# Attention's middle tiles written out, and a prologue in another order

## The edit

The loops over tiles 1 to 4 on the four compute engines become Python loops, so that every tile is written out with constants for its waits. In the prologue ScalarE runs a small exponential first, takes each table once for both halves, and does the first arctangent with the first sines; VectorE squares the second half itself; `phases` of batch 0 and of batch 1 and the first transposes come ahead of `factors` of batch 0 and `near` and `onward` of batch 1. SyncE's loop stays.

```diff
@@ gpsimd, scalar, vector, tensor: the tile loop @@
-            with act.Fori(1, TILES - 1) as i:
-                tile(i, True, False)
+            for i in range(1, TILES - 1):
+                tile(i, True, True)
@@ scalar: def step @@
                     turned_q(i, g)
                     turned_k(i, g)
+                if static and n == 0:
+                    steps_out(0, 0)
+                    decays(0, 1)
@@ scalar: prologue @@
-            act.wait_ge(s["zeroed"], 8)
+            act.wait_ge(s["zeroed"], 4)
+            nc.scalar.activation(sine[:, 0:1], tiny[0:1, :], ACT.Exp)
             squares(0, 0)
             absolute(0, 0)
-            squares(0, 1)
+            magnitude(0, 0)
+            act.wait_ge(a_in[1], 32)
             absolute(0, 1)
-            magnitude(0, 0)
             magnitude(0, 1)
             logs(0, 0)
+            logs(0, 1)
             seed_turn(0, 0)
-            angle(0, 0)
-            logs(0, 1)
             seed_turn(0, 1)
             decays(0, 0)
+            nc.scalar.activation(sine[:, 1:2], tiny[0:1, :], ACT.Sin)
+            angle(0, 0)
+            rounded(0, 0)
+            cos_sin(0, 0)
             onward_out(0, 0)
-            rounded(0, 0)
-            steps_out(0, 0)
-            cos_sin(0, 0)
-            decays(0, 1)
@@ vector: new function @@
+            def self_squares(hf):
+                wait(dve, a_in[hf], 32)
+                nc.vector.tensor_tensor(part(seed, hf), part(are, hf), part(are, hf), ALU.mult).then_inc(s["self_squared"], 1)
+                nc.vector.tensor_tensor(part(ratio, hf), part(aim, hf), part(aim, hf), ALU.mult).then_inc(s["self_squared"], 1)
@@ vector: prologue @@
-            dve.wait_ge(s["cst_in"], 48)
-            dve.wait_ge(s["zeroed"], 8)
-            nc.vector.tensor_copy(tri_r[:], mats[:, C_TRI, :]).then_inc(s["tri_ok"], 1)
             square_sum(0, 0)
-            flips(0, 0)
+            self_squares(1)
             square_sum(0, 1)
             denominator(0, 0)
             cap(0, 0)
             denominator(0, 1)
             cap(0, 1)
-            flips(0, 1)
+            dve.wait_ge(s["cst_in"], 48)
+            dve.wait_ge(s["zeroed"], 8)
+            flips(0, 0)
             log_ratio(0, 0)
             log_decay(0, 0)
+            nc.vector.tensor_copy(tri_r[:], mats[:, C_TRI, :]).then_inc(s["tri_ok"], 1)
+            flips(0, 1)
             exact_den(0, 0)
@@ tensor: def step @@
                     turned(i, g, "q")
                     turned(i, g, "k")
+                if static and n == 0:
+                    factors(0, 0)
+                    near(0, 1)
+                    onward(0, 1)
@@ tensor: prologue @@
-            pe.wait_ge(s["tri_ok"], 1)
             near(0, 0)
             onward(0, 0)
+            pe.wait_ge(s["tri_ok"], 1)
             phases(0, 0)
-            factors(0, 0)
-            near(0, 1)
-            onward(0, 1)
             phases(0, 1)
```

More of the change, by code:

```diff
@@ L140, in attention @@
         xT = sb("xT", [P, 2, DM])
-        mark = sb("mark", [1, 1])
+        mark, sine = sb("mark", [1, 1]), sb("sine", [1, 2])
         tiny, quarter, soft, big = (sb(n, [P, 1]) for n in ("tiny", "quarter", "soft", "big"))
@@ L150, in attention @@
                  "q_turned k_turned q_ev k_ev q2b_ok scored masked kv_ok m_ok t_ok s_ok y_ok y_out "
-                 "xt_ok xt_out lg_ok lg_out y_st0 y_st1 tri_ok").split()
+                 "xt_ok xt_out lg_ok lg_out y_st0 y_st1 tri_ok self_squared").split()
         s = {n: sem(n) for n in names}
@@ L315, in _ @@
             tile(0, True)
-            with pool.Fori(1, TILES - 1) as i:
-                tile(i, False)
+            for i in range(1, TILES - 1):
+                tile(i, True)
             tile(TILES - 1, True)
@@ L502, in square_sum @@
             def square_sum(t, hf):
-                wait(dve, s["squared"], t * 4 + (hf * 2 + 2))
+                if not isinstance(t, int) or t:
+                    wait(dve, s["squared"], t * 4 + hf * 2)
+                elif hf == 0:
+                    wait(dve, s["squared"], 2)
+                else:
+                    wait(dve, s["self_squared"], 2)
                 nc.vector.tensor_tensor(part(seed, hf), part(seed, hf), part(ratio, hf), ALU.add).then_inc(s["summed"], 1)
+            def self_squares(hf):
+                wait(dve, a_in[hf], 32)
+                nc.vector.tensor_tensor(part(seed, hf), part(are, hf), part(are, hf), ALU.mult).then_inc(s["self_squared"], 1)
+                nc.vector.tensor_tensor(part(ratio, hf), part(aim, hf), part(aim, hf), ALU.mult).then_inc(s["self_squared"], 1)
             def denominator(t, hf):
@@ L719, in _ @@
             tile(0, True, True)
-            with dve.Fori(1, TILES - 1) as i:
-                tile(i, True, False)
+            for i in range(1, TILES - 1):
+                tile(i, True, True)
             tile(TILES - 1, False, True)
@@ L871, in _ @@
             tile(0, True, True)
-            with pe.Fori(1, TILES - 1) as i:
-                tile(i, True, False)
+            for i in range(1, TILES - 1):
+                tile(i, True, True)
             tile(TILES - 1, False, True)
```

## The computation

```python
B, H, S, D = 4, 8, 768, 48
mag = np.sqrt(a_re * a_re + a_im * a_im)
scale = np.minimum(mag, 0.999) / (mag + 1e-06)
a_re_n, a_im_n = (a_re * scale, a_im * scale)
for t in range(S):
    ar, ai = (a_re_n[:, :, t, :, None], a_im_n[:, :, t, :, None])
    new_re = ar * S_re - ai * S_im
    new_im = ar * S_im + ai * S_re
    kv = np.einsum('bhd,bhe->bhde', k[:, :, t], v[:, :, t])
    S_re, S_im = (new_re + kv, new_im)
    y[:, :, t] = np.einsum('bhd,bhde->bhe', q[:, :, t], S_re)
# then: mixture of experts (384 -> 1024 -> 384, 8 experts), then
# h = max(x @ w1, x @ w2, x @ w3); out = h @ w_out
```

## Baseline

| | before |
|---|---|
| median of 3 runs | 1165.55 us |
| profiled execution, its own time | 1163.2 us |
| its span | 1161.4 us |
| granted TensorE clock, mean | 0.891 |
| TensorE, VectorE, ScalarE, GpSimd busy | 1005.5, 650.8, 566.1, 208.2 us |
| first 50 us: TensorE, VectorE, ScalarE busy | 14.92, 21.21, 30.86 us |
| 200 to 275 us (in the loop): the same | 60.53, 61.12, 55.29 us |
| instructions in the trace | 27825 |

### Its profile

One profiled execution on the slowest core, in us unless ns is written; L12 is line 12 of the kernel. 1 busy time (PEld: TensorE's weight loads), 2 busy tenths in 40 slices (PEclk: granted clock), 3 DMA queues, 4 the chain that ended last, 5 costly groups with the idle time before them and its releaser, 6 DMA issues. The chain is left out here.

```text
span 1161.4 us, 27825 instructions
## 1 busy us (share of the span) xinstructions
PE 1005.5 (87%) x10408; PEld 868.8 (75%) x10409; DVE 650.8 (56%) x1370; ACT 566.1 (49%) x911; POOL 208.2 (18%) x193
## 2 busy tenths in 40 slices
PE   0688787787887788747999999999989999999997
PEld 0466665665666566737999999999968888888886
DVE  4478887887787888853565555655552112221210
ACT  7577676767785776312445545544442222222221
POOL 2222121212121212122111110000002222222222
PEclk9668778877887888857999999999989999999999
DMA  9304241433242311084213303311000000000000
GB/s 185 67 15 97 64 97 37 97 82 66 49 97 51 84 37 43 24 302 144 98 54 129 129 21 122 109 41 69 1 1 14 15 28 1 28 1 28 14 14 28
DMA packets 172057, 74.94 MB, mean 65 GB/s; under 512 B 152864, under 2 KB 165280, under 8 KB 171936
## 3 DMA queue, kind: packets, MB, share of 16 engines
q1 hardware_dynamic: 165408, 59.15, 20.2%
q0 software_dynamic: 3072, 9.44, 2.5%
q10 hardware_dynamic: 3456, 4.72, 1.1%
HBM read 63.86 MB, written 9.44 MB: 63 GB/s over the span
## 5 line engine op out<-in xcount | busy, mean ns | idle before, releaser
L1173 PE MATMUL B<-xT,W 128*128 x1488 | 173.8, 278 | 1.2 <-ACT xT L979 1.2
L1173 PEld LDWEIGHTS B<-xT,W 128*128 128x128 f32 x1488 | 171.5, 194 | 1.8 <-issue 1.8
L1102 DVE TENSOR_TENSOR W2l<-W,W2h 128x768 fp32r<-128x768 f32 x124 | 113.2, 955 | 38.0 <-ACT W2h L999 37.5
L1358 PE MATMUL L<-zT,high 128*128 128x512 f32 x324 | 127.5, 394 | 1.8 <-DVE zT_low L1317 1.8
L1358 PE MATMUL L<-zT_low,high 128*128 128x512 f32 x324 | 127.4, 393 | 0.0
L1358 PE MATMUL L<-zT,low 128*128 128x512 f32 x324 | 127.3, 393 | 0.0
L999 ACT ACTIVATE W2h<-W 128x768 fp32r x124 | 104.5, 846 | 34.5 <-PE B L1191 31.7
L299 POOL TENSOR_TENSOR qn<-qe,trig 128x384 f32<-128x384 f32 x48 | 61.1, 1273 | 265.3 <-ACT trig L371 262.0
L1260 POOL TENSOR_TENSOR h_low<-h_full,hz 128x512 fp32r<-128x512 f32 x36 | 46.4, 1290 | 316.9 <-ACT hz L1295 316.9
L1330 DVE TENSOR_TENSOR m<-L,m 128x512 f32<-128x512 f32 x36 | 24.9, 692 | 132.2 <-PE L L1358 132.2
L1295 ACT ACTIVATE hz<-h_full 128x512 fp32r<-128x512 f32 x36 | 22.8, 632 | 151.3 <-DVE h_full L1336 151.3
(11 more groups left out here) (172 smaller groups left out, 2025.8 us busy)
## 6 DMA issues: line engine op xcount, KB each, us to landing
W<-in_moe_w SPq DMA_DIRECT2D x16, 1536.0 KB, 9.1
are<-in_a_re SPq DMA_DIRECT2D x12, 384.0 KB, 4.1
aim<-in_a_im SPq DMA_DIRECT2D x12, 384.0 KB, 5.1
qin<-in_q SPq DMA_DIRECT2D x24, 192.0 KB, 3.1
kin<-in_k SPq DMA_DIRECT2D x24, 192.0 KB, 3.5
vin<-in_v SPq DMA_DIRECT2D x24, 192.0 KB, 3.0
vblk<-in_v SPq DMA_DIRECT2D x96, 48.0 KB, 2.4
attention_rows<-ysb ACTq DMA_DIRECT2D x24, 192.0 KB, 2.8
```

Source lines behind the costliest of these rows:

```text
L1102: nc.vector.tensor_tensor(W2l[:, g], w2raw[:, bass.ds(base + g * GC, GC)], W2h[:, g], ALU.subtract).then_inc(s["w2_low_ok"], 1)
L1173: ins = nc.tensor.matmul(banks[2 * p + half][:, j % 4 * P:(j % 4 + 1) * P], W1[:, w, c * FF + j * P:c * FF + (j + 1) * P], xf[:, bass.ds(x ...
L1358: ins = nc.tensor.matmul(out_, stationary(a_, c), moving(b_, c), start=(c == 0 and k == 0), stop=(c == count - 1 and k == 2))
```

## A guess before measuring

Attention, the first 500 us, was taken as bound by a ring of TensorE, VectorE and ScalarE, not one engine. 1165.5 - 10 (loop seams) - 9 (prologue) = 1146.5 us, 8 times in 10 between 1141 and 1153.

## On the chip

Faster: a run takes 1.2% less time than it did.

The changed kernel took 1151.12 us (median of four runs, 1150.4 to 1151.69) against 1165.66 us (median of four, 1164.06 to 1166.12): 14.5 us less, a ratio of 0.9877 with a 95% interval of 0.986 to 0.9894.

A forecast was written before the change was run, and what follows sets the result against it.

The forecast's parts named there:

- This term: Loop over tiles 1 to 4: three seams between rounds, each batch falling to about 17.6 us, 3 x 3.2 = 10 us gained.
- the ring: Attention's middle tiles: TensorE, VectorE and ScalarE, each 70 to 80% busy, hand work round; a gap on one shows in the time.
- the steps inside a round: Inside a loop round: tile 0, already written out, has much the same pitch, so no gain was counted beyond the seams.
- The prologue, the step that was off: Before the first group: five table loads for nine, cosines and sines at about 31 us, transposes about 33; 9 us gained.
- the giving back: Prologue: the second batch's sums now come behind the first transposes, so its tail comes at about 41 us, before 49.84.
- The way to the other side: Four written-out tiles, four times the code: fetching costs each of 32 middle groups 1 us, giving 1178 us; slower, chance 0.03.

## Looking back

### Why the prediction held, and where its sum was off

**The main cause.** The kernel became 14.5 us faster, and most of it is the loop: with the four middle tiles written out and the prologue left as it was, the kernel took 1154.88 us, 10.05 us less than the one beside it. At each of the three seams between rounds TensorE had idled up to 3.1 us and VectorE some 2.3 us at the same time; the batch across it took 20.4 to 21.8 us, and 17.7 us without. That is 9.9 us by the trace, and 10 us was forecast, from the way out of the loop, where the same batch had taken 17.57 us. This term was right.

**Which seam.** The prediction spoke of TensorE's gap as that of the ring. It isn't the only one: with TensorE alone in a loop the three batches took 20.8 to 22.0 us, with VectorE, ScalarE and GpSimd in loops and TensorE written out still 20 us. So TensorE and at least one of the other three had to be written out for the whole gain; the trace points to VectorE, idle 2.2 to 2.4 us there.

**Nothing else in the loop costs.** The prediction counted nothing for the steps inside a round. With two rounds of two tiles, every wait still with a value from a register, the batches away from the seam took 17.67 us: right.

**What a seam waits for.** The traces record the packets of the two instruction queues. Before the change TensorE's three idle times at the seams (195.35 to 198.49, 273.85 to 276.60 and 351.51 to 354.24 us) each have one packet of 16384 bytes of the first queue begin 0.2 to 0.5 us after their start (195.84, 274.02, 351.67 us); VectorE's three each have one of 8192 bytes of the second queue begin 0.1 to 0.2 us after their start. Over all kernels with a loop it is so in 8 of TensorE's 10 idle times at a seam and in all 10 of VectorE's, and each time the engine goes on 1.6 to 1.8 us after the packet's end. In tiles 1 to 4 the kernel before fetched 38 and 20 such packets, the written-out one 35 and 16; with TensorE alone in a loop it was 38 and 16, with the other three in loops 35 and 21. So a round's end comes with a fetch of code for the engine that loops. The Trainium skill ("Runtime: NRT & Kernel Launch", section "Instruction fetch mechanics") says that fetching runs ahead only in order, and that a taken branch out of the window that is held must wait for the target's page. The traces agree in kind. What fills the 1.6 to 1.8 us after the packet they do not show, and no run took the fetch away and kept the loop.

**The prologue, the step that was off.** The prediction had the second batch's tail (`tail`, the last of its decays) at about 41 us instead of 49.84, and so 9 us gained. It came at 44.40: 5.4 us. The direction and the cause of the giving back were right, its size was not. More than two thirds of the miss came before the first transposes, which began at 35.37 and not at 33, since the first cosines and sines were ready at 33.3 and not at 31. ScalarE loads three tables fewer (six for nine; the prediction had five, and the sixth, at 33.28, is behind the sines), but what it saved it then spent waiting, 4.64 us for the first phases alone, and their matmuls took TensorE 3.5 us (27.07 to 30.58) where they had taken 2.6. The other 1.0 us is the chain behind the transposes, 9.0 us to the tail where 8 had been reckoned: the 16 small matmuls of the factors took 2.62 us where the old prologue had 1.53, near and onward 1.6 us each, and between them the exponentials. Why the same matmuls took longer stays open: the windows show a granted clock of 1.00 in these stretches of both traces, but the clock's own records begin only at 34.8 us before the change and at 50.6 after it. With the sums of the second batch put back ahead of the transposes, and the tables as in the change, the tail came at 48.11, 3.7 us later.

The Trainium skill ("ScalarE: Activation LUTs", section "What ACT_TABLE_LOAD costs") gives 1283 ns for a load, and the trace agrees with 1.28 us; its further 1380 ns for each switch are not in this trace, where the old prologue's absolute value ended at 12.19, the load began at 12.21 and the square root at 13.50.

**Why 14.5 and not 19.** The prologue was counted 3.6 us too high. The 1 us that is left is within the scatter of the runs. The two traces differ by 11.6 us only, since the execution traced before was 2.5 us under its median, and there two more stretches tell against the change: tile 0 took 1.2 us longer, and the last groups of attention 3.4 us, against 10.9 gained in tiles 1 to 4.

The last groups go with TensorE's granted clock, which the prediction left out. They do the same work in every kernel. Where the clock over their first 18 us was 0.86 or 0.87 they took 27.9 to 28.2 us (four kernels, the one before among them), at 0.78 30.3 and 31.1 us (two), at 0.60 31.6 and 32.9 us (the changed kernel, and that with the old prologue written out). What sets the clock there no run shows.

The clock does not explain the rest. Three of the middle tiles' third batches took 19.2 to 19.3 us instead of 20.6 to 20.8, and two of the first batches 20.8 instead of 19.3; the mean clock over the short ones was 0.77 to 0.79, over the long ones 0.75 to 0.88. Tile 0 is the same in the five kernels that have the new prologue as it stands, and all reached its second batch at 50.7 to 50.8 us; from there to tile 1's second batch they took 70.4, 71.7, 73.6, 74.4 and 75.9 us, at mean clocks of 0.77, 0.76, 0.75, 0.75 and 0.78. Why is open. A sum of stretches of single traces is no better than some us here.

**The way to the other side.** Slower by fetching more code, 1178 us, did not happen: there is less fetched (74 and 39 instruction packets for 78 and 43), and a written-out tile runs no slower than a looped one without its seam (73.7 to 75.5 us against 75.0).

### What to carry to other kernels

In a pipeline where engines hand work round, compare the step that crosses the loop's seam with the same step at the way out of the loop: the difference times the seams was what writing out brought here, and two tiles a round brought most of it (tiles 1 to 4 took 301.3 us, written out 299.7, looped 310.6). Several engines have a seam at the same place, so take it away on all that are near the path: on TensorE alone it left 2.3 of some 3.3 us a seam. Moving work from ahead of a first result to behind it gains the distance less the chain that now follows: sum that chain too, with the longest time that the trace shows for the same matmuls (the factors' took 1.5 us in one place of the old prologue and 2.7 in the next).

### What the runs showed of the hardware that was not expected

The end of a round leaves TensorE idle for 2.3 to 3.1 us, whether the other engines loop or not, and VectorE for 2.2 to 2.4 us, whether TensorE loops or not; in 18 of these 20 idle times a packet of an instruction queue begins within 0.5 us of their start, and the engine goes on 1.6 to 1.8 us after its end. The same instructions from the same start (50.7 to 50.8 us) end a tile up to 5.6 us apart. Two of these kernels were granted 0.77 and 0.80 in the first 6 us from there, 0.66 and 0.78 in the next, 0.72 and 0.56 in the one after. TensorE's granted clock stood at 0.50 for 12 us in which it was busy throughout (6.00 of 6.00 us in both windows), after a window at 0.78 in which it was busy for 3.59 of 6 us.
